# Attention in steps of 128, and expert 1's weights split behind it, in a kernel of retention, routed experts and a gated block

## The edit

A step of the attention is 128 tokens wide (`STEP`), so a pair has four full steps and one of 64. The scores of a step are computed in column halves of 64 keys. The turning products stay in chunks of 96, but six of them are issued together, once per pair of heads, behind the second step of the next pair. The tables of decay are made for 128. During the attention only the eight pieces of expert 0 are loaded and split, one per two pairs; the eight of expert 1 are loaded by the same queue behind it and split on POOL: two before its share of the routing, six behind the gathers.

```diff
     C = CHUNK
     NC = S // C
+    R = STEP
+    RN = -(-S // R)
...
     k_in = place("k_in", [P, HP, S], F32)
-    kn_in = place("kn_in", [C, 2, NC, P], F32)
-    v_in = place("v_in", [C, HP, NC, P], F32)
+    kn_in = place("kn_in", [R, 2, RN - 1, P], F32)
+    v_in = place("v_in", [R, HP, RN, P], F32)
     q_blocks = place("q_blocks", [P, 2, 2, S], F32)
-    k_dec = place("k_dec", [C, 2, NC - 1, P], F32)
-    probs = place("probs", [C, 3, 2, C], F32)
+    k_dec = place("k_dec", [R, 2, RN - 1, P], F32)
...
-        STEPS = [(i, b2, hp, c) for i in range(B // 2) for b2 in range(2) for hp in range(HP) for c in range(NC)]
+        def steps_before(n):
+            return n * RN
+        def width(c):
+            return R if c < RN - 1 else REM
+        EARLY = 2
+        STEPS = [(i, b2, hp, c) for i in range(B // 2) for b2 in range(2) for hp in range(HP) for c in range(RN)]
+        def scale_q(eng, u, hp, h, first, end):
+            d = slice(h * DH, (h + 1) * DH)
+            t = slice(first * R, min(end * R, S))
+            n, wide = (1, REM) if first == RN - 1 else (end - first, R)
+            return eng.tensor_tensor(
+                q_blocks[d, u, h, t].rearrange("p (c t) -> p c t", c=n),
+                q_in[d, u, t].rearrange("p (c t) -> p c t", c=n),
+                q_decay_c[d, hp:hp + 1, 0:wide].broadcast_to([DH, n, wide]), ALU.mult)
...
-            def weights_in(i, half, hp):
-                sp.wait_ge(split_done, (2 * i + half) * HP + hp + 1)
-                j = half * HP + hp
+            def weights_in(piece):
+                sp.wait_ge(split_done, piece + 1)
+                i, j, hp = piece // NP_E, piece % NP_E, piece % HP
...
                 if n == 1:
                     sp.dma_start(consts[:, DECAYS - P:NCONST - P], consts_dram[:, DECAYS:NCONST]).then_inc(consts_in, 16)
-                if n:
-                    weights_in(*PAIRS[n - 1])
-            weights_in(*PAIRS[-1])
+                if n % 2:
+                    weights_in(n // 2)
+            for piece in range(NP_E, 2 * NP_E):
+                weights_in(piece)
             sp.dma_start(b_rows[:, :], b_spatial.rearrange("(a s) -> a s", a=1).broadcast_to([P, S])).then_inc(bias_in, 16)
...
+            def split_1(j):
+                n = NP_E + j
+                pool.wait_ge(stage_in[j % HP], 16 * (n // HP + 1))
+                hi, lo = (w[:, 1, j * PIECE:(j + 1) * PIECE] for w in (w_hi, w_lo))
+                nc.gpsimd.tensor_tensor(hi, stage[:, j % HP, :], zero[:, 0:1].broadcast_to([P, PIECE]), ALU.add).then_inc(hi_done, 1)
+                pool.wait_ge(hi_done, n + 1 + NP_E)
+                nc.gpsimd.tensor_tensor(lo, stage[:, j % HP, :], hi.bitcast(F32), ALU.subtract).then_inc(split_done, 1)
+            pool.wait_ge(split_done, HP + NP_E)
+            split_1(0)
+            split_1(1)
             pool.wait_ge(slots_split, 1)
             for t in ON_POOL:
                 nc.gpsimd.tensor_scalar(r_lanehot[:, t, :], cc("lane_no", C), r_lane[:, t:t + 1], cc("token_no", C)[:, t:t + 1],
...
                     pool.wait_ge(x_gather[(t - AHEAD) % 4], 16 * ((t - AHEAD) // 4 + 1))
                     pool.sem_inc(x_gathered, 1)
+            for j in range(2, NP_E):
+                split_1(j)
             pool.wait_ge(tables_done, 1)
             hold(pool)
...
             def scores(i, b2, hp, c):
                 n = pair(i, b2, hp)
-                u, k = hp % 2, c % 3
+                m = steps_before(n) + c
+                u, k = hp % 2, m % 3
                 if c == 0:
                     pe.wait_ge(k_here[hp], 16 * (2 * i + b2 + 1))
-                    pe.wait_ge(q_scaled, 2 * n + 2)
+                    pe.wait_ge(q_scaled, 4 * n + 4)
                     if n == 0:
                         pe.wait_ge(first_q, 1)
-                if n == 0 and c == NC // 2:
+                if n == 0 and c == EARLY:
                     pe.wait_ge(first_q, 2)
-                pe.wait_ge(probs_ready, n * NC + c + 1)
-                nc.tensor.matmul(score_ps[:, k, :], k_in[:, hp, c * C:(c + 1) * C],
-                                 q_blocks[:, u, :, c * C:(c + 1) * C]).then_inc(scores_ready, 1)
+                if n == 0 and c == RN - 1:
+                    pe.wait_ge(first_q, 4)
+                pe.wait_ge(probs_ready, m + 1)
+                for first in range(0, width(c), DH):
+                    mm = nc.tensor.matmul(score_ps[first:first + DH, k, 0:2 * width(c)],
+                                          k_in[:, hp, c * R + first:c * R + first + DH],
+                                          q_blocks[:, u, :, c * R:c * R + width(c)])
+                mm.then_inc(scores_ready, 1)
             def state_of(i, b2, hp, c):
...
-            def turn_and_logits(i, b2, hp, c):
-                n = pair(i, b2, hp)
-                k = c % 2
-                pe.wait_ge(out_copied, n * NC + c + 3)
-                if n or c:
-                    pe.wait_ge(rows_copied, n * NC + c)
-                if hp == 0 and c == 0:
+            def turn_and_logits(n, half):
+                hp, u = n % HP, n % 2
+                pe.wait_ge(out_copied, steps_before(n) + 2 + (-(-(S // 2) // R) if half == 0 else RN))
+                if n:
+                    pe.wait_ge(rows_copied, 2 * n + half)
+                elif half == 0:
                     pe.wait_ge(gate_in, 32)
                     pe.wait_ge(idents_ready, 1)
-                nc.tensor.matmul(turn_ps[k], x_turned[:, k, :], ident_gate[:, hp, :]).then_inc(turned, 1)
+                for c in range(NC // 2):
+                    t = half * (S // 2) + c * C
+                    mm = nc.tensor.matmul(turn_ps[half][:, c, :], x_turned[:, u, t:t + C], ident_gate[:, hp, :])
+                mm.then_inc(turned, 1)
             scores(*STEPS[0])
             scores(*STEPS[1])
             for m, (i, b2, hp, c) in enumerate(STEPS):
                 if m + 2 < len(STEPS):
                     scores(*STEPS[m + 2])
-                if c < NC - 1:
+                if c < RN - 1:
                     state_of(i, b2, hp, c)
                 output(i, b2, hp, c)
-                if m:
-                    turn_and_logits(*STEPS[m - 1])
-            turn_and_logits(*STEPS[-1])
+                n = pair(i, b2, hp)
+                if c == 1 and n:
+                    turn_and_logits(n - 1, 0)
+                    turn_and_logits(n - 1, 1)
+                if c == RN - 1 and n == NPAIRS - 1:
+                    turn_and_logits(n, 0)
+            turn_and_logits(NPAIRS - 1, 1)
             pe.wait_ge(consts_in, 16)
...
-                nc.scalar.copy(x_sb[:, u, c, :], turn_ps[c % 2]).then_inc(rows_copied, 1)
-                if c == NC - 1:
-                    act.wait_ge(rows_copied, (n + 1) * NC + 1)
-                    act.dma_start(x_rows[ds((2 * i + b2) * S, S), hp * P:(hp + 1) * P].rearrange("(c p) d -> p c d", p=C),
+                nc.scalar.copy(x_sb[:, u, half * (NC // 2):(half + 1) * (NC // 2), :], turn_ps[half]).then_inc(rows_copied, 1)
+                if half:
+                    act.wait_ge(rows_copied, 2 * (n + 1) + 1)
+                    act.dma_start(x_rows[ds(b * S, S), hp * P:(hp + 1) * P].rearrange("(c p) d -> p c d", p=C),
                                   x_sb[:, u, :, 0:P]).then_inc(x_stored[u], 16)
...
             for m, (i, b2, hp, c) in enumerate(STEPS):
                 n = pair(i, b2, hp)
-                act.wait_ge(out_ready, n * NC + c + 1 + PRIME_OUT)
-                act.wait_ge(turned, n * NC + c + 1)
-                nc.scalar.copy(x_turned[:, c % 2, :], out_ps[:, c % 2, :]).then_inc(out_copied, 1)
-                if m:
-                    rows_of(*STEPS[m - 1])
-                if c < 2 and n:
-                    weights_hi(n - 1, c)
-                if c >= NC - 2 and n == NPAIRS - 1:
-                    weights_hi(n, c - (NC - 2))
-            rows_of(*STEPS[-1])
+                act.wait_ge(out_ready, m + 1 + PRIME_OUT)
+                if n >= 2 and c == 0:
+                    act.wait_ge(turned, 2 * (n - 1))
+                nc.scalar.copy(x_turned[:, n % 2, c * R:c * R + width(c)], out_ps[:, m % 2, 0:width(c)]).then_inc(out_copied, 1)
+                if c == 2 and n:
+                    rows_of(n - 1, 0)
+                    rows_of(n - 1, 1)
+                if n and c == 3:
+                    weights_hi((n - 1) // 2, (n - 1) % 2)
+                if n == NPAIRS - 1 and c == RN - 1:
+                    weights_hi(n // 2, n % 2)
+            rows_of(NPAIRS - 1, 0)
+            rows_of(NPAIRS - 1, 1)
             act.wait_ge(less_ready, 1)
-            nc.scalar.activation(r_exp[:, :, :], r_less[:, :, :], ACT.Exp).then_inc(act_step, 1)
+            nc.scalar.activation(r_exp[:, :, :], r_exp[:, :, :], ACT.Exp).then_inc(act_step, 1)
...
             def mask(i, b2, hp, c):
                 n = pair(i, b2, hp)
-                dve.wait_ge(scores_ready, n * NC + c + 1)
+                m, t = steps_before(n) + c, width(c)
```

(82 more changed lines are left out.)

70 lines of the change are left out of this document (36 added, 34 removed).

## The program it belongs to

```python
# attention: B, H, S, DH = 4, 8, 576, 64
scores = scale * q @ k.T                        # gamma[h] = 1 - 2 ** (-5 - h)
x = (scores * where(i >= j, gamma[h] ** (i - j), 0)) @ v

# routed experts: E = 8, D = 512, F = 1024, one expert per token
logits = x @ w_gate; local = sigmoid(x @ w_local)
e = argmax(logits[s]) if s == 0 or local < 0.5 else e_of_previous_token
y = softmax(logits)[e] * (relu(x @ w1[e]) @ w2[e])

# gated block: d_ff = 1024
h = relu(y @ w_in); u, v = halves of h
out = (u * (w_spatial @ layernorm(v) + b_spatial)) @ w_out
```

## The kernel as it stood

| what | value |
|---|---|
| time, median of 3 runs | 682.12 us (680.86 to 684.03) |
| span of the profiled execution | 680.6 us |
| TensorE (PE) busy | 666.0 us, 98% of the span |
| DVE, ACT, POOL busy | 283.4, 213.1, 367.3 us |
| PE busy in 17 to 100 us | 82.77 of 83.00 us, granted clock 1.00 |
| PE busy in 150 to 155 us | 5.00 us, granted clock 0.52 |
| DMA share in 17 to 100 us, 100 to 182 us | 0.97, 0.52 |
| POOL w_hi copy of one piece (L620), x48 | 1.93 us mean |
| POOL w_lo subtraction (L622), x48 | 2.40 us mean |
| POOL between 195.8 and 409.7 us | one split behind the other |
| PE share of the chain that ended last | 92% |

### Profiler output for the unedited kernel

How to read it: one execution, slowest core, us unless ns; L and a number is a source line. 1 busy time by engine, 2 the same in 40 slices (tenths; PEclk the granted TensorE clock), 3 DMA queues, 4 the chain that set the end, 5 groups by cost and what they waited for, 6 DMA issues and landing times.

```text
span 680.6 us, 13476 instructions
## 1 busy us (share of the span) xinstructions
PE 666.0 (98%) x4361; PEld 556.4 (82%) x4362; DVE 283.4 (42%) x603; ACT 213.1 (31%) x500; POOL 367.3 (54%) x227
## 2 busy tenths in 40 slices
PE   7999999999999999999999999999999999999997
PEld 6767777687888888888888888888998998998996
DVE  4666666682232332331432232345364076056041
ACT  2555555502222222222122122233533334244212
POOL 3655556147459999999999996988030010000000
PEclk9999999979999999999999999999999999999999
DMA  9998887206934334444344442351121002100102
GB/s 278 327 291 251 262 250 220 54 17 205 322 140 154 128 123 149 139 152 137 124 141 138 139 154 77 98 157 44 37 68 57 16 19 75 47 1 6 58 1 79
DMA packets 59065, 87.43 MB, mean 128 GB/s; under 512 B 5440, under 2 KB 32352, under 8 KB 58912
## 3 DMA queue, kind: packets, MB, share of 16 engines
q1 hardware_dynamic: 40736, 63.69, 30.1%
q0 software_dynamic: 3440, 11.27, 5.6%
q10 hardware_dynamic: 14848, 11.90, 5.6%
HBM read 70.84 MB, written 17.84 MB: 130 GB/s over the span
## 4 chain that ended last, share of the span: by engine, by line
PE 92%; DVE 4%; ACT 2%; DMA 1%; issue 1%; SPq 0%; DVEq 0%; ACTq 0%
PE ps L839 33%; PE ps L829 22%; PE ps L765 6%; PE ps L719 4%; PE ps L733 3%; PE ps L876 3%; PE ps L836 3%; PE ps L840 2%; PE ps L751 2%; PE ps L746 2%; PE ps L827 2%; PE ps L830 2%; PE ps L857 1%; PE ps L1017 1%; PE ps L698 1%; PE ps L932 1%
## 5 line engine op out<-in xcount | busy, mean ns | idle before, releaser
L622 POOL TENSOR_TENSOR w_lo<-stage,w_hi 128x1024 f32 x48 | 115.1, 2399 | 8.0 <-POOL w_hi L620 8.0
L620 POOL TENSOR_TENSOR w_hi<-stage,zero 128x1024 f32 x48 | 92.8, 1934 | 7.3 <-issue 7.3
L829 PE MATMUL ps<-w_lo,w_hi 128*128 128x288 f32 (+1 forms) x252 | 86.0, 341 | 0.0
L839 PE MATMUL ps<-w_lo,ht_hi 128*128 x184 | 72.8, 396 | 0.0
L839 PE MATMUL ps<-w_lo,xt_hi 128*128 x184 | 72.8, 395 | 0.0
L576 POOL TENSOR_TENSOR q_blocks<-q_in,consts_sb 64x576 f32<-64x576 f32 x30 | 42.1, 1402 | 49.1 <-PE ps L751 42.9
L1429 DVE TENSOR_TENSOR xt_lo<-ps,xt_hi 128x512 fp32r<-128x512 f32 x25 | 17.3, 691 | 121.2 <-ACT xt_hi L1103 121.2
L1116 ACT CAST ht_hi<-ps 128x512 fp32r<-128x512 f32 x50 | 26.9, 591 | 124.5 <-PE ps L876 124.5
L829 PE MATMUL ps<-w_hi,w_lo 128*128 128x288 f32 (+1 forms) x189 | 64.5, 342 | 0.0
L829 PE MATMUL ps<-w_hi 128*128 128x288 f32 (+1 forms) x189 | 64.5, 341 | 0.0
L839 PE MATMUL ps<-w_hi,ht_hi 128*128 x161 | 63.7, 396 | 0.0
(11 more groups left out here) (208 smaller groups left out, 1481.0 us busy)
## 6 DMA issues: line engine op xcount, KB each, us to landing
stage<-in_w SPq DMA_DIRECT2D x64, 512.0 KB, 3.6
y_slots<-y_sb ACTq DMA_DIRECT2D x24, 256.0 KB, 2.2
q_in<-in_q_t SPq DMA_DIRECT2D x16, 288.0 KB, 4.3
k_in<-in_k_t SPq DMA_DIRECT2D x16, 288.0 KB, 5.2
v_in<-in_v_n SPq DMA_DIRECT2D x16, 288.0 KB, 5.8
x_rows<-x_sb ACTq DMA_DIRECT2D x16, 288.0 KB, 3.5
out<-out_sb SPq DMA_DIRECT2D x16, 256.0 KB, 2.0
kn_in<-in_k_n SPq DMA_DIRECT2D x16, 240.0 KB, 5.1
```

Of the source, the lines that this page charges most:

```text
L620: nc.gpsimd.tensor_tensor(hi, stage[:, j % HP, :], zero[:, 0:1].broadcast_to([P, PIECE]), ALU.add).then_inc(hi_done, 1)
L622: nc.gpsimd.tensor_tensor(lo, stage[:, j % HP, :], hi.bitcast(F32), ALU.subtract).then_inc(split_done, 1)
L829: nc.tensor.matmul(to, *p, start=False, stop=False)
L839: nc.tensor.matmul(to, *p, start=False, stop=False)
```

## Expected

TensorE was taken to set the attention's pace, giving 7 us back; the late slot lists then cost about 16.5 us net of that gain, and the low clock 1 us more: 699 us, range 692 to 706.

## On the chip

New time over old: 1.0466, so slower.

The changed kernel takes 713.93 us (712.57 to 714.73) against 682.18 us: a ratio of 1.0466 (95% interval 1.0446 to 1.0486), 31.8 us slower. The profiled executions are 710.7 and 680.6 us long.

What follows compares the result with a forecast made beforehand.

Steps and rivals of the forecast that it cites:

- The main cause: Behind the attention, expert 1's split lands on GpSimd, pieces 10 and 11 behind all 25 gathers: about 16.5 us net loss.
- The wait for the slot lists through the SyncE queue: Before the third tile: lists are stored behind piece 15 in an in-order queue, reaching TensorE near 195 instead of 178.55 us.
- Two splits end near 185 us: On GpSimd after the gathers, landed at 176 us: two splits at 1.93 + 0.17 + 2.40 us end near 185.
- the sum: From second gather to third tile: gathers 7 us earlier, landed 176, splits near 185, store near 186, lists near 195 us.
- 7 us back: In the attention: wider steps save some 5.3 instead of 5.7 us a pair, estimated 7 us over 16 pairs.
- The gathers and the list reads: Behind the routing: gathers one each 1.24 us, ending near 174 us; TensorE gets the lists some 9 us after the store.
- The restart at the low granted clock: At the third tile: TensorE, after idling some 25 us, may restart at the lower clock, 1 us more.
- Later splits are hidden: After the third tile: GpSimd runs about 9 us later than before, TensorE 17, so later splits cost nothing.

## Review

### Why the prediction was right in its direction and wrong in its size

Predicted was 699 us (692 to 706), measured 713.93 us against 682.18 before. What it said, point by point, with what was measured:

- **The main cause: right, and undersized.** Moving expert 1's splits to GpSimd behind the attention is the loss. Moved alone, with the steps of 96 kept, the kernel took 719.06 us, 37 us more; the wide steps alone took 668.95 us, 13 us less. In the changed kernel the third tile starts 28.8 us late and TensorE waits 25.3 us in front of it.
- **The wait for the slot lists through the SyncE queue: right, but not the only one.** I held that wait for the whole cause. With the lists ahead of the last two pieces of weights in that queue the time was 707.74 us, only 6 us less, because the third tile is expert 1's first and waited 19.5 us for the same split. That expert 0 has only two tiles I had not read.
- **"Two splits end near 185 us", which release the lists: the step that failed.** They ended at 196.6 us, 11.6 us later: 7.3 us by a term that the sum left out, a slower routing, 2.3 us by a smaller gain of the attention (below), and 2 us by the stretch of the gathers and splits. The sum had the routing as long as before. But two splits run beside it, and four VectorE operations of about 0.2 us took 1.8 to 2.3 us each until GpSimd's operation ended. From the last logits to the first gather 24.35 us passed (128.26 to 152.61 us) against 17.07 us before (132.98 to 150.05 us): 7.3 us left out. One of the four, a copy of 1x25 elements, took 2.34 us; in a version with no split ahead of the routing it took 0.17 us. The Trainium skill states this pairing (GPSIMD Engine Reference, Specifications): the two share SBUF interfaces, with contention for VectorE operations in a 2-port mode or with two SBUF inputs. The trace agrees: the copy, the two with scalars and the addition, which has two SBUF inputs, were held; the mode of the other three is not in the trace. The reduction at 134.19 us took its usual 0.34 us, but it began at the border of two GpSimd operations. With the weights moved alone another reduction, with one input, ran at 141.42 us inside GpSimd's subtraction of 141.16 to 143.59 us and took 0.35 us.
- **"7 us back" from the attention: mis-sized, on two sides.** At its end 4.7 us had come back. TensorE's own work for a pair fell much more than I priced, to 5.90 us instead of 7.3 (a pair took 7.7 before), and a new wait took most of it: the weights' subtraction, moved to the end of a pair and 1.33 instead of 0.69 us long beside GpSimd's scaling of the queries, held VectorE's state copy, and TensorE idled 1.32 us for it. With the subtraction moved to where TensorE turns the output to rows, a pair fell from 7.39 to 5.90 us and the kernel to 693.09 us.
- **Why TensorE's work fell: not seen at all.** I scaled the rows by columns, 0.4 us a pair. Most of the gain is at the borders between products of different column width, the width being the columns of the stationary operand. Before, the turning and the scores of 96 columns stood among products of 64 in every step, two borders a step and twelve a pair; now all but the six turning products have 64 columns and the six stand together, two a pair. Ten borders at 0.13 to 0.17 us (the sizes below) are 1.3 to 1.7 of the 1.8 us from 7.7 to 5.90 us; with the 0.4 us of the columns that makes 1.7 to 2.1. Scores of a full step in one product of 128 columns, eight borders more, cost 1.4 us a pair more; the turning products cut into parts of 64 and 32 columns took 1.05 us less sorted by width than alternating, with eight changes fewer. These runs bear the size out; that the change's own gain splits this way is worked out from them, and the cause inside the array was not measured. The Trainium skill (TensorEngine Tiling (Array Packing), Key Properties) says that changing the tiling mode drains the engine; the 0.13 to 0.17 us a change agree in kind; the page gives no size for it.
- **The gathers and the list reads: nearly right.** From the first gather to the first split 35.5 us, 33 predicted at 1.24 us a gather. This had some luck: before, waits for landings made it 1.56 us each on average (second gather 151.52, last 187.32 us), in the changed kernel 1.29; from the store of the lists to the third tile 9.8 us, 9 predicted. The restart at the low granted clock cost 1.6 us, 1 predicted.
- **"Later splits are hidden": right** in the changed kernel, which has no later wait for GpSimd. It is right only because the third tile is so late: with that wait taken away, the sixth tile waited 26.9 us for expert 2, and the time was 707.02 us. In neither order did GpSimd have room for the 35 us of added splits.

Together: the third tile is 4.7 us earlier by the attention, 7.3 us later by the routing and 26.3 us later by what stands between the first gather and it (28.5 us before, 54.8 after); with 1.6 us of low clock that makes 30.5 us, of 30.1 us between the spans. The prediction had the third tile near 195 us; it started at 207.38.

A version beats both kernels: wide steps, twelve of the sixteen pieces split in the attention with VectorE's part under the turning products, and the last four by ScalarE and VectorE behind it. It took 659.32 us, ratio 0.9669 (0.9648 to 0.9691).

### What to carry to other kernels

Before work is moved to an engine that looks idle, follow that engine to the end of the kernel: here it was to split one piece behind the other from 195.8 to 409.7 us, and 35 us of splits more came back as a wait of TensorE of 19.5 to 26.9 us in the three orders that were run. In an in-order DMA queue ask of each load what its buffer waits for, and what stands behind it. Among small fp32 products keep one column width, gather those of another width in one block, and keep long VectorE operations away from the place where the next state or mask is due. Look at what runs beside them on GpSimd: it can make them several times longer.

### What was not expected of the hardware

- A product of 32, 96 or 128 columns beside products of 64 cost 0.13 to 0.17 us a change. 96 keys in parts of 64 and 32 made the kernel before 54 us slower (736.48 us), about half of it by such changes, while two halves of 64 made the wide steps 21 us faster than one product of 128 (693.09 against 714.07 us).
- A one-partition copy of 25 elements on VectorE took 2.34 us beside GpSimd, 0.17 us without it. The kernel before shows the same already: one of VectorE's copies of 128x512 elements (`x_cur<-xg`) took 0.42 us at the least and 2.57 us at the most.
- The DMA share was 0.97 in the attention at 7.7 us a pair, and 0.95 with TensorE always busy at 5.90 us a pair and half as many pieces of weights loaded: a share near 1 did not show a limit.
